# Attention into two mixtures of experts: packing in pairs of heads, another order of the rounds, turns amid the expert products, inputs in runs of 2 KB

## The edit

The packing product takes two heads per call: half as many calls, each with 64 weight columns and 128 moving columns, of which half the results are used; `pp` is stored with both heads' columns, and its turn is four transposes of which the copy picks the used blocks. VectorE's scaling of phi comes behind the first packing. The second pack scores of round 0 go to banks 4 to 7. The order of the steps of the rounds is another one on PE, ACT and DVE. In stage two the turn of the hidden rows comes one or more products later, the products with w_in write four groups of 32 partitions in one bank and are spread over all partitions by four products at the end, the column sums of w_out are seven adds, and its splitting goes in halves. q, v, w1 and w2 lie in memory as pieces of 128 x 512, so that each run is 2 KB; k is as before.

```diff
-                sp.dma_start(places[place], w1[n] if n < 8 else w2[n - 8]).then_inc(w_slot_in[place], 16)
+                sp.dma_start(places[place].rearrange("p (c n) -> p c n", n=512),
+                             (w1[n] if n < 8 else w2[n - 8]).rearrange("c p n -> p c n")).then_inc(w_slot_in[place], 16)
...
-                sp.dma_start(vbuf[:, :], v[i]).then_inc(v_in, 16)
+                sp.dma_start(vbuf[:, :].rearrange("p (c n) -> p c n", n=512), v[i].rearrange("c p n -> p c n")).then_inc(v_in, 16)
...
+        def scores_bank(i, b):
+            return 4 if (i, b) == (0, 1) else 0
+
+        def turn_bank(i, r):
+            return (0, 2, 4)[r] if i == 0 else (4, 0, 2)[r]
...
                 if b == 0:
                     pe.wait_ge(p_ready, i + 1)
                     wait(pe, ppT_ready, i)
-                else:
+                elif i > 0:
                     pe.wait_ge(a_exp, 4 * i + 2)
...
             def pk(i, b):
...
                 for x in range(2):
-                    c = x * HD
                     for n, (t, r0, rows) in enumerate(parts):
-                        for a in range(PAIRS):
-                            last = nc.tensor.matmul(ps[32 * a:32 * a + 32, b, c:c + HD],
-                                                    packs_tok[r0:r0 + rows, t, x * P + a * PACKS:x * P + (a + 1) * PACKS],
-                                                    v_t[r0:r0 + rows, t, a * P + x * HD:a * P + (x + 1) * HD],
+                        for g in range(2):
+                            last = nc.tensor.matmul(by_half[64 * g:64 * g + 64, x, :, :],
+                                                    packs_tok[r0:r0 + rows, t, x * P + g * 2 * PACKS:x * P + (g + 1) * 2 * PACKS],
+                                                    by_head[r0:r0 + rows, t, x, 2 * g:2 * g + 2, :],
                                                     start=n == 0, stop=n == len(parts) - 1)
...
             def tp(i):
-                pe.wait_ge(pp_ready, i + 1)
-                for b in range(2):
-                    last = nc.tensor.transpose(ps[:, 2, b * P:(b + 1) * P], pp[i % 2][:, b * P:(b + 1) * P], ident[:, :])
+
+                pe.wait_ge(pp_ready, 2 * i + 2)
+                for e in range(2):
+                    for b in range(2):
+                        c = e * 2 * P + b * P
+                        last = nc.tensor.transpose(ps[:, 2, c:c + P], pp[i % 2][:, b, e, :], ident[:, :])
...
+            ts(0, 0)
+            sb(0, 1)
             sa(1, 0)
-            sb(0, 1, (read_sb(0, 0),))
-            ts(0, 0)
+            ts(0, 1, (read_su(0, 0),))
+            sb(0, 2)
+            ph(0, (read_sb(0, 2),))
             sa(1, 1)
-            ta(1, 0, (read_sb(0, 1),))
...
-                for f in range(2):
-                    last = nc.tensor.matmul(ps[:, f, :], slot_outT[:, kc, :, :].rearrange("p r s -> p (r s)"),
-                                            w_in_sb[:, kc, f * 512:(f + 1) * 512], start=kc == 0, stop=kc == KC - 1)
...
+                for r in range(G4):
+                    last = nc.tensor.matmul(ps[32 * r:32 * r + 32, 7, 0:2 * P], slot_outT[:, kc, :],
+                                            w_in_sb[:, kc, r * 2 * P:(r + 1) * 2 * P], start=kc == 0, stop=kc == KC - 1)
...
+            for n in range(5):
+                into_hidden(n)
+            turn_hidden(0)
+            for n in range(5, 8):
+                into_hidden(n)
+            out_of_hidden(0, 0)
+            turn_hidden(1)
+            out_of_hidden(0, 1)
+            out_of_hidden(1, 0)
+            turn_o(0)
+            out_of_hidden(1, 1)
...
+            turn_o(3)
+            add_g(3)
+
+            pe.wait_ge(g_copied, 1)
+            for r in range(G4):
+                nc.tensor.matmul(ps[:, r, 0:2 * P], same_slot[32 * r:32 * r + 32, :], g_spread[32 * r:32 * r + 32, :],
+                                 start=True, stop=True).then_inc(g_wide, 1)
...
-            dve.wait_ge(phi_in, 16)
-            nc.vector.tensor_scalar(phi_sb, phi_sb, 8.0, None, ALU.mult).then_inc(phi_ready, 1)
+
+            def scale_phi():
+                dve.wait_ge(phi_in, 16)
+                nc.vector.tensor_scalar(phi_sb, phi_sb, 8.0, None, ALU.mult).then_inc(phi_ready, 1)
+
             ma(0, 0, 0)
             ma(0, 0, 1)
             ma(0, 1, 0)
             ma(0, 1, 1)
-            po(0)
+            sums_a(0)
+            po(0, 0)
+            po(0, 1)
+            scale_phi()
```

More of the change, by code:

```diff
@@ L64, in build @@
         attn = [attn2[:, n * 2 * TOK:(n + 1) * 2 * TOK].rearrange("p (t c) -> p t c", t=RT) for n in range(2)]
[L66 to L76, removed]
+        loose = sb("loose", [P, 7 * 2 * P + 3 * RT * SLOTS])
+        p_raw = loose[:, 0:256].rearrange("p (n c) -> p n c", c=PACKS)
+        ppT = loose[:, 256:512]
+        pp = [loose[:, 512 + n * 512:1024 + n * 512].rearrange("p (b e c) -> p b e c", b=2, e=2) for n in range(2)]
+        phi_sb = loose[:, 1536:1664].rearrange("p (a s) -> p a s", a=PAIRS)
+        pphi = loose[:, 1664:1792].rearrange("p (x c) -> p x c", x=2)
+        c_sb, dT, d_tok = (loose[:, 1792 + n * RT * SLOTS:1792 + (n + 1) * RT * SLOTS] for n in range(3))
+        u_part = dT[:, 0:2 * P]
+        uT = d_tok[:, 0:4 * SLOTS].rearrange("p (n s) -> p n s", n=4)
+        c_sb, d_tok = (x.rearrange("p (t s) -> p t s", t=RT) for x in (c_sb, d_tok))
         c_cat = sb("c_cat", [P, RT, P])
-        uT = sb("uT", [P, 4, SLOTS])
         acc = sb("acc", [P, P])
@@ L415, in _ @@
             pool.wait_ge(g_in, 16)
-            nc.gpsimd.tensor_tensor(wo_raw, wo_raw, gl.unsqueeze(2).to_broadcast([P, FC, DM]), ALU.mult)\
-              .then_inc(wo_scaled, 1)
+            for n in range(2):
+                half = wo_raw[:, 4 * n:4 * n + 4, :]
+                nc.gpsimd.tensor_tensor(half, half, gl[:, 4 * n:4 * n + 4].unsqueeze(2).to_broadcast([P, 4, DM]), ALU.mult)\
+                  .then_inc(wo_scaled, 1)
             def c_copy(m, x):
@@ L480, in sa @@
                         for x in range(2):
-                            last = nc.tensor.matmul(ps[32 * a:32 * a + 32, 2 * x + n, 0:SEQ // 2],
+                            last = nc.tensor.matmul(ps[32 * a:32 * a + 32, scores_bank(i, b) + 2 * x + n, 0:SEQ // 2],
                                                     p_raw[64 * x:64 * x + 64, PAIRS * b + a, :],
@@ L662, in _ @@
             mx(0)
-            ph(1, (read_sb(1, 0),))
+            sb(1, 1, (read_sb(1, 0),))
             ts(1, 0, (read_exp(0), read_logits(0), read_max(0)))
-            sb(1, 1, (read_ph(1),))
+            ga(0, (read_sb(1, 1),))
             sa(2, 1)
-            sb(1, 2, (read_sb(1, 1),))
+            tu(0)
             ts(1, 1, (read_su(1, 0),))
-            tc(0, 0, (read_sb(1, 2),))
-            ga(0)
+            sb(1, 2, (read_ut(0),))
+            ta(2, 0, (read_sb(1, 2),))
+            ta(2, 1)
@@ L694, in _ @@
+            tc(0, 1)
             ts(2, 1, (read_su(2, 0),))
-            ga(1, (read_ta(3, 0),))
+            tc(0, 2, (read_ut(1),))
+            sl(1, (read_tc(0, 1),))
+            ts(2, 2, (read_su(2, 1),))
+            ph(2, (read_slot(1), read_tc(0, 2)))
+            ta(3, 0, (read_ph(2),))
             ta(3, 1)
[L697 to L700, removed]
             ta(3, 2)
+            tb(2, 0, (read_ta(3, 0),))
             pk(3, 0)
-            tb(2, 0, (read_slot(1), read_tc(0, 2)))
+            tc(1, 0, (read_tb(2, 0),))
@@ L704, in _ @@
             pk(3, 1)
-            tb(2, 1, (read_tb(2, 0),))
+            tb(2, 1, (read_tc(1, 0),))
             tp(3)
             tb(2, 2, (read_tb(2, 1),))
+            tc(1, 1, (read_tb(2, 2),))
+            tc(1, 2)
             lg(2, (read_su(2, 2),))
-            sb(3, 0)
+            sb(3, 0, (read_tc(1, 2),))
             mx(2)
@@ L712, in _ @@
             ts(3, 0, (read_exp(2), read_logits(2), read_max(2)))
-            sb(3, 2, (read_sb(3, 1),))
-            ga(2, (read_sb(3, 2),))
-            tc(1, 0)
+            ga(2, (read_sb(3, 1),))
+            sb(3, 2, (read_u(2),))
             ts(3, 1, (read_su(3, 0),))
-            ph(3, (read_u(2), read_tc(1, 0)))
-            tb(3, 0, (read_ph(3),))
+            tu(2, (read_sb(3, 2),))
+            sl(2)
+            tc(2, 0)
             ts(3, 2, (read_su(3, 1),))
[L720 to L728, removed]
+            tb(3, 0, (read_slot(2), read_tc(2, 0)))
+            ph(3, (read_tb(3, 0),))
+            tc(2, 1, (read_ph(3),))
+            tc(2, 2)
+            tb(3, 1, (read_tc(2, 2),))
+            tb(3, 2, (read_tb(3, 1),))
             lg(3, (read_su(3, 2),))
@@ L741, in _, with into_hidden @@
             pe.wait_ge(slotT_done, 1)
-            for n in range(8):
+            def into_hidden(n):
                 gg, kc = divmod(n, KC)
@@ L751, in _, with turn_hidden, out_of_hidden @@
                 last.then_inc(w_used, 1)
[L752 to L759, removed]
+            def turn_hidden(gg):
+                pe.wait_ge(relu_done, gg + 1)
+                if gg == 0:
```

(285 more changed lines are left out.)

104 lines of the change are left out of this document (54 added, 50 removed).

## The program it belongs to

```python
def sm_attn(qq, kk, vv):                      # all softmaxes subtract the maximum, add 1e-9 to the sum
    a = softmax(scale * qq @ kk.T); return a @ vv
p_packed = sm_attn(p, k, v)                   # 8 batches, 8 heads, 32 packs against 576 tokens, head size 64
x = sm_attn(q, p_packed, p_packed)            # back to 576 tokens, then laid out as 4608 x 512
logits = x @ phi                              # 4608 x 32 slots (8 experts of 4 slots)
d = softmax(logits, axis=0)                   # over all tokens
slot_out[e] = relu((d.T @ x)[e] @ w1[e]) @ w2[e]      # w1: 8 x 512 x 1024, w2: 8 x 1024 x 512
x = softmax(logits, axis=1) @ slot_out        # 4608 x 512
h = x @ w_in                                  # 4608 x 1024
solu = h * softmax(h, axis=1)
out = layernorm(solu) * g_ln @ w_out          # 4608 x 512, all in float32
```

## Baseline

| | before |
|---|---|
| median of 3 runs | 442.05 us (437.55 to 442.37) |
| profiled execution: time; span | 441.69 us; 439.5 us |
| PE, DVE, ACT, POOL busy, share of the span | 84%, 61%, 51%, 23% |
| stage one, stage two, stage three by the chain of waits | 0 to 160.7, 160.7 to 211.9, 211.9 to 439.5 us |
| 165 to 200 us: DMA busy share | 0.97, 1.01 and 0.94 in three stretches (412, 429, 398 GB/s) |
| 200 to 220 us: DMA busy share | 0.01 |
| 50 to 75 us and 150 to 165 us: granted TensorE clock | 0.66 of full |
| packets | 37808, 21520 of them under 2 KB |

### Profiler output for the unedited kernel

How to read it: one execution, slowest core, us unless ns; L and a number is a source line. 1 busy time by engine, 2 the same in 40 slices (tenths; PEclk the granted TensorE clock), 3 DMA queues, 4 the chain that set the end, 5 groups by cost and what they waited for, 6 DMA issues and landing times.

```text
span 439.5 us, 9297 instructions
## 1 busy us (share of the span) xinstructions
PE 370.4 (84%) x3537; PEld 275.6 (63%) x3537; DVE 267.0 (61%) x350; ACT 224.2 (51%) x354; POOL 99.4 (23%) x321
## 2 busy tenths in 40 slices
PE   1378678776876588798699899999999999999997
PEld 0154454554654343665377688888888888888885
DVE  0205608725948421664756878888887888888840
ACT  1135526534645420131575666776676667666741
POOL 2000400300403104200052433323333332232220
PEclk9997858896989869899999899999999999999999
DMA  8869986998997289991005666666666666766651
GB/s 304 362 225 379 356 327 244 408 380 303 420 394 271 91 314 398 431 424 70 0 25 181 229 238 217 212 217 229 222 221 236 226 212 206 237 223 220 228 192 48
DMA packets 37808, 111.17 MB, mean 253 GB/s; under 512 B 3984, under 2 KB 21520, under 8 KB 34448
## 3 DMA queue, kind: packets, MB, share of 16 engines
q1 hardware_dynamic: 37776, 110.71, 67.7%
HBM read 83.96 MB, written 26.74 MB: 252 GB/s over the span
## 4 chain that ended last, share of the span: by engine, by line
PE 74%; DVE 8%; ACT 7%; issue 6%; DMA 4%; SPq 1%; POOL 0%; DVEq 0%; ACTq 0%; POOLq 0%
PE ps L845 14%; PE ps L838 13%; PE ps L839 13%; PE ps L505 4%; PE ps L792 4%; PE ps L749 3%; PE ps L810 3%; DMA turned<-phi 3%; PE ps L493 2%; PE ps L548 2%; PE ps L481 2%; PE ps L527 2%; PE ps L776 2%; ACT pack L894 1%; PE ps L575 1%
## 5 line engine op out<-in xcount | busy, mean ns | idle before, releaser
L838 PE MATMUL ps<-wo_hi,u_hi 128*128 128x512 f32 x288 | 112.6, 391 | 1.0 <-ACT u_hi L1086 0.9
L839 PE MATMUL ps<-wo_lo,u_hi 128*128 128x512 f32 x288 | 112.3, 390 | 0.0
L845 PE MATMUL ps<-wo_hi,u_lo 128*128 128x512 f32 x288 | 72.1, 393 | 1.9 <-DVE u_lo L1413 1.9
L845 PEld LDWEIGHTS ps<-wo_hi,u_lo 128*128 128x128 f32 x288 | 54.4, 189 | 13.6 <-DVE u_lo L1413 2.3
L838 PEld LDWEIGHTS ps<-wo_hi,u_hi 128*128 128x128 f32 x288 | 54.4, 189 | 12.9 <-issue 1.6
L839 PEld LDWEIGHTS ps<-wo_lo,u_hi 128*128 128x128 f32 x288 | 54.2, 188 | 11.2
L1388 DVE TENSOR_REDUCE small<-ps 128x1 f32<-128x1024 f32 x36 | 43.9, 1222 | 25.2 <-PE ps L810 24.4
L1100 ACT ACTIVATE qbuf<-ps,small 128x1024 f32<-128x1024 f32 x36 | 40.3, 1119 | 35.1 <-DVE small L1388 35.1
L1106 ACT ACTIVATE attn<-qbuf,small 128x1024 f32<-128x1024 f32 x36 | 41.6, 1156 | 23.7 <-POOL small L432 23.6
L1399 DVE SCALAR_TENSOR_TENSOR qbuf<-ps,qbuf 128x1024 f32<-128x1024 f32 x36 | 44.0, 1225 | 13.8 <-ACT qbuf L1100 10.5
L1413 DVE TENSOR_TENSOR u_lo<-kbuf,u_hi 128x1024 fp32r<-128x1024 f32 x33 | 40.1, 1215 | 6.4 <-ACT u_hi L1086 6.4
(11 more groups left out here) (148 smaller groups left out, 512.6 us busy)
## 6 DMA issues: line engine op xcount, KB each, us to landing
u_dram<-attn SPq DMA_DIRECT2D x33, 512.0 KB, 2.7
kbuf<-u_dram SPq DMA_DIRECT2D x132, 128.0 KB, 2.7
wslots<-w SPq DMA_DIRECT2D x8, 2048.0 KB, 14.0
kbuf<-k SPq DMA_DIRECT2D x8, 1152.0 KB, 10.2
vbuf<-v SPq DMA_DIRECT2D x4, 2304.0 KB, 9.3
qbuf<-q SPq DMA_DIRECT2D x4, 2304.0 KB, 9.7
out<-attn SPq DMA_DIRECT2D x36, 256.0 KB, 2.3
kbuf<-w SPq DMA_DIRECT2D x2, 2048.0 KB, 19.4
```

Source lines behind the costliest of these rows:

```text
L838: nc.tensor.matmul(ps[:, bank, :], u_hi[buf][:, fc, :], wo_hi[:, fc, :], start=fc == 0, stop=False)
L839: nc.tensor.matmul(ps[:, bank, :], u_hi[buf][:, fc, :], wo_lo[:, fc, :], start=False, stop=False)
L845: last = nc.tensor.matmul(ps[:, bank, :], u_lo[buf][:, fc, :], wo_hi[:, fc, :], start=False, stop=fc == FC - 1)
```

## A guess before measuring

Stage three, over half of the span, was untouched, so only the 211.9 us before it could change. Terms: 442 - 8.5 + 3 - 2 - 6 = 428.5, taken as 428 us; range 418 to 439.

## Timing with the edit

The edit saved 3.6% of the run time.

The changed kernel took 424.98 us (423.14 to 425.65) against 441.58 us (437.55 to 442.37) for the kernel before: ratio 0.9639, 95% interval 0.9581 to 0.9696, so 16.6 us by the medians and 3.6% by the ratio.

The account below looks back on a forecast made before the run.

Parts of the forecast that it names:

- The start: Start of stage one: phi scaled later starts the first maximum 6.5 us sooner, second scores in own banks another 2; -8.5 us.
- Packing: Packing product, stage one: +6 us streaming in four rounds, 1 to 1.5 for transposes, halved instructions might remove 4; +3 us.
- Order of the rounds: Other order of the rounds' steps: shuffles stalls of below 1 us each; counted as -2 us.
- Stage two: Stage two, 51.2 us before: TensorE alone would save 8, but the last weights now set the end; -6 us.
- the tail: End of stage two: 6 us behind the last weights, which arrive about 39 us after the stage's start.
- Runs of 2 KB: Weight transfers in stage two: should move at about the same rate; 5% slower would cost 2 us.
- strongest way to the other side: Packing streams double at half clock, short runs lower the transfer rate a tenth (16 us): 446 us; slower by over 1%: 0.05.

## Afterwards

### Why the prediction was right, and where its terms were not

Predicted were 428 us (418 to 439), faster; measured 424.98. The total holds by luck: the term for packing was too dark by 10 to 19 us, and those for stage two, the order and the run length were together too bright by 10 to 12. The main cause of the gain is that stage one was freed of two things: the wait for phi in front of the first maximum (moving it alone in the kernel before: 435.75 against 441.56 us), and the packing of one head per call, before which TensorE stood still for want of instructions, as far as the trace tells, and behind which it ran at half clock, the lower of its two levels (undoing the pairs alone in the changed kernel: 432.22 us; adding them to the kernel with phi later: 435.75 to 419.96 us). These two alone, without the rest of the change, gave 419.96 us, so the rest cost 5.0 us by the medians, of which the runs of 2 KB are 3.8.

- **The start, predicted -8.5 us: right.** The packing product of round 0 began at 17.2 instead of 26.0 us, 8.8 us sooner. With phi's scaling moved alone it began at 18.9 us, 7.1 sooner, and the kernel took 5.8 us less; the other 1.7 us, a start beside the first exponentials in banks of its own, were read from the traces and not run alone.
- **Packing, predicted +3 us: wrong in sign.** The forecast added 6 us for the doubled streaming and 1 to 1.5 for turns and took off 4, about half of the 8.6 us of stalls for issue. The step that failed is this last one. The doubled streaming was rightly seen and even too small: half a round took 2.78 us instead of 1.66 at full clock, 9 us in eight halves. But all stalls before the product went (8.6 us before, none after), one of 2.6 us before the small phi products too, and with them the half clock that followed, which had no term: in the kernel with phi later alone, TensorE stood still from 22 to 26 us and had a clock of 0.51 behind it; with pairs added it was 1.00, and over 17 to 124 us the mean rose from 0.84 to 0.97. Pairs are worth 7.2 us in the changed kernel and 15.8 in the old order, where their storage changed with them. How the 15.8 splits between stalls and clock no run separates, and why it is more than the 7.2 is not shown.
- **Order of the rounds, predicted -2 us: no gain shown.** With long rows the changed kernel, new order and new stage two included, took 421.19 us; the old order with phi later and pairs took 419.96 us. Their intervals overlap (0.9464 to 0.9606 and 0.9416 to 0.9542).
- **Stage two, predicted -6 us: nothing.** With stage two put back the time was 425.14 us. The forecast saw that the weights set its end, but took 39 us for them and 6 for the tail. They took 43.7 us (144.3 to 188.0) and 8.7 (to 196.7). The rounds now end 16 us earlier, but 67 MB must still arrive before the end of stage two, which at the 387 GB/s reached is 173 us (67/0.387); up to 125 us the transfers ran almost without a gap, and from 150 us again (the mean DMA share of 125 to 150 us was 0.73). The last weights came at 188.0 us; what stage two saved on TensorE became a wait of it for weights, 6.7 us in three waits, where the trace with the old stage two lists none. In the changed kernel the chain of waits has one piece of 22.2 us of transfer there. The bytes give a floor and not the whole time: what the gap before 150 us cost was not run.
- **Runs of 2 KB, predicted 0 to +2 us: under-sized.** With long rows the changed kernel took 421.19 us, 3.8 us less. What the forecast had as its strongest way to the other side, a rate lower by a tenth, nearly did happen: 387 instead of 419 GB/s from 25 to 50 us and 393 instead of 431 from 150 to 165 us, both at full DMA share. It cost 3.8 us and not 16. SyncE was also held longer, 5.35 and 5.23 us for two issues that took 0.33 and 0.80 with long rows, each with a transfer of k behind it. In the kernel before, whose transfers had gaps, the same runs cost nothing (440.51 against 441.56 us). The Trainium skill, "Perfetto Trace Analysis", section DMA Optimizations, says that larger transfers fill the bandwidth better and puts significant overhead below 2 KB; these runs agree in direction, and show 8 to 9% lost at 2 KB itself against rows of 16 to 18 KB.
- **Stalls for issue.** With phi later and single heads the first one came behind 139 matrix instructions of the packing product, which took 3.01 us or 22 ns each, and as many weight loads. That the stall is a wait for more instructions rests on two things: half as many calls removed it while other run lengths did not, and each of the 17 stalls of over 1 us in the four kernels with single heads ended 1.2 to 1.5 us behind a packet of 16 KB on the queue that the profile names "instruction". In the kernels with pairs such packets came too, without a stall before the packing product. Whose instructions they carry the profile does not say, so the reading is strongly supported and not proven. The Trainium skill, "Runtime: NRT & Kernel Launch", section Instruction fetch mechanics, has instructions refilled in blocks of 256 and calls the cost mostly hidden. The stalls of 1.0 to 4.7 us here differ from that, and the measurement decides.

### What to carry to other kernels

A stall of a few us called "issue" in front of many tiny products is not a small term: count what the granted clock does behind it, and try fewer, larger calls even where half of their results are thrown away. A wait for an input that is only needed later can cost nearly its full length when it stands first in an engine's list: here 5.8 of 6.5 us. When a stage is shortened, add up the bytes that it must still receive: here the freed stage one made the transfers the limit, and from then on a run length that had cost nothing cost 4 us, and TensorE time saved beside the weights was worth nothing. A change of many parts is worth taking apart even when it gains: here two parts alone took 419.96 us and all five 424.98.

### What the hardware showed that was not expected

- Short matrix instructions could be run through at 22 ns each, and then TensorE stood still for 1.0 to 4.7 us; the stalls appeared in all four kernels with single heads (8.6 to 10.2 us before that product) and in none of the four with pairs. Three of those four had one of 1.0 to 1.9 us before a product with w2 in stage two.
- After an idle stretch of 4 us the granted clock went from 1.00 to 0.51; behind a stall of 2.8 us the kernel before ran at 0.50 from 52 to 68 us.
- At a full DMA share and in the same stretch 2 KB runs moved 393 GB/s and rows of 16 to 18 KB 431 GB/s (150 to 165 us).
- Each stall of over 1 us before the packing product ended 1.2 to 1.5 us behind a packet of 16 KB on the queue named "instruction".
- With short runs a single issue of a 2 MB transfer held SyncE for up to 8.0 us, against at most 0.88 us with long rows.
